# The router's gate moved into SoLU's down projection, with its product formed between the stages

## The chip, the cores and the metric

The kernel runs on one core of a Trainium2 chip. The metric is the time of one execution on the device, in microseconds; the time of a kernel is the median of its runs.

## What is computed

Three layers one behind the other: attention within clusters (16 head-batches of 768 tokens, 64 wide), a SoLU layer (512 to 1024 and back, over 1536 tokens), and a mixture of eight experts of which each token takes one. The part around the change:

```python
def _moe_ref(x, w_in, w_out, g_ln):            # SoLU, 1536 tokens
    h = x @ w_in                               # 512 -> 1024
    sm = softmax(h)
    solu = h * sm
    ln = (solu - mu) / np.sqrt(var + 1e-06) * g_ln
    return (ln @ w_out).astype(np.float32)     # 1024 -> 512
...
def _moe2_ref(x, w_gate, w1, w2, capacity):    # w_gate: 512 x 8
    logits = x @ w_gate
    expert_idx = np.argmax(logits, axis=1)
    gate_w = softmax(logits)[np.arange(N), expert_idx]
    ...                                        # a token's place: how many before it chose the same expert
    y = relu(disp @ w1) @ w2                   # per expert, at most `capacity` rows
    out[i] = gate_w[i] * y[expert_idx[i], pos[i]]
```

## The kernel before

Three blocks follow each other, with a barrier of all engines between them: `attention`, `solu_block`, `experts`. Every wide product is made of three matmuls of values cut in a high and a low part (hi x hi, hi x lo, lo x hi); GpSimd cuts the weights and ScalarE and VectorE the activations. The order on each engine is written out by hand, and semaphores join them.

**End of attention (lines 800 to 808).** TensorE makes `up(0)` and `up(1)` of SoLU (24 matmuls of 512 columns each), turns the last pair of heads in two groups of three (`turn_x`), and turns tile 0's normalised rows (`turn_ln(0)`, eight transposes). W_in and W_out are loaded in pieces over the heads through `dense_raw`; GpSimd multiplies W_out by g and cuts it.

**SoLU (lines 842 to 1183).** 12 tiles of 128 tokens, called rounds here. In round i TensorE does `turn_ln(i)`, `up(i+2)` with `positions` after its first third, `turn_x2(i-1)` (four transposes of the finished row block, waiting for its eviction), and `down(i)`: 24 matmuls of 512 columns, with `gate(i-1)` (four fp32 matmuls with 8 columns) after half of them. ScalarE does `lnt_high(i)`, cuts x, takes the root, evicts the turned block (`x2t_out_of`), makes the exponentials `exps(i+2)`, evicts `x2` of tile i, and makes the router's exponentials (`gate_exps`). VectorE does `lnt_lo(i)`, `weight_rows` and `place_rows` of tile i-2, `normalise(i+1)` (which waits for the root on ScalarE before L115 and ends with ln in L120), `top(i+2)` and `pick_expert(i-1)`. GpSimd cuts x, sends tile i-5 to its places in HBM with an indirect DMA (`send`, L963), and cuts one piece of the first expert's weights. For the last two tiles `turn_ln` stands in the `down` of the tile before. `pos_ps` and the logits lie in one bank, x2 in another.

After the last `down` the block still has to evict, turn, gate, pick, position, place and send tile 11. GpSimd waits for all stores; then comes the barrier.

**Experts (lines 1186 to 1547).** SP loads the sorted rows of x (L1281), TensorE turns them (L1470) and makes up and down of each expert (L1477, L1517). W_out's and W_in's buffers serve as the second pair of weight buffers.

Of the kernel before, what the change touches and what calls it, by code (L numbers as in the profile page):

```python
# [5 lines left out]
F32 = mybir.dt.float32  # L6
F32R = mybir.dt.float32r
# [8 lines left out]
P = 128  # L16
# [13 lines left out]
def const_layout(n_clusters, n_experts, tiles_per_expert):  # L30

    at, out = 0, {}
    for name, width in (("identity", P), ("before", P), ("cluster_rank", n_clusters),
                        ("expert_rank", n_experts), ("tile_bit", n_experts * tiles_per_expert)):
        out[name] = (at, width)
        at += width
    return out, at


class SoluStart:  # L40
# [4 lines left out]
    def __init__(self, nc, sb, psum, sem, x_t, win, xs, ident):  # L45
# [13 lines left out]
        self.one_ps = [psum(f"one_ps{s}", [P, 512]) for s in range(2)]  # L59
# [34 lines left out]
    def normalise(self, dve, i, s, e_sb, z, ln):  # L94
# [17 lines left out]
        chain(V.tensor_scalar(root[:, 0:1], mv[:, 1:2], 1e-6, None, ALU.add))  # L112
        dve.wait_ge(self.root_done, i + 1)
# [9 lines left out]
    def up(self, pe, i, s, positions=None):  # L123
# [22 lines left out]
def attention(nc, a, x_t, win, wout, start, consts, const_at, x2_dram):  # L146
# [17 lines left out]

    with ExitStack() as ctx:
# [34 lines left out]
        g_col = sb("g_col", [P, a["g_ln"].shape[1]], F32)  # L200
        dense_raw = [sb(f"dense_raw{r}", [P, FF], F32) for r in range(2)]
        ident16 = sb("ident16", [P, P], BF16)
        empty_row = sb("empty_row", [P, DM + 2], F32)

        s_ps = start.h_ps
        t_ps = [start.lnt_ps[:, i, :] for i in range(2)]
        pv_ps, misc = start.one_ps
        misc16 = misc[:, :].bitcast(BF16)
        first_e, first_z = (dense_raw[r][:, :].rearrange("p (b n) -> p b n", n=512) for r in range(2))
# [15 lines left out]
        empty_set, filled = sem("empty_set"), sem("filled")  # L225
        cleared, cent_step, cent_sq, cent_tr, cent_ready, ident_cut = (
# [16 lines left out]
        def dense_piece(part, j):  # L243
# [4 lines left out]
            return wout[part][:, c:c + 2, :].rearrange("p c n -> p (c n)")  # L248
# [9 lines left out]
        def as_banks(x):  # L258
            return x.rearrange("p (a b) -> p a b", a=2)

# [15 lines left out]
        def _(sp):  # L276
# [38 lines left out]

            def load_dense(j):
# [12 lines left out]
            sp.dma_start(consts[:, :], a["consts"]).then_inc(const_in, 16)  # L329
# [12 lines left out]
            sp.dma_start(g_col[:, :], a["g_ln"]).then_inc(g_in, 16)  # L342
            for j in range(2):
                load_dense(j)
            sp.wait_ge(empty_set, 2)
            for h in range(HEADS):
# [1296 lines left out]
```

## Time and profile before

| | before |
|---|---|
| median of 3 runs | 660.6 us (660.54 to 662.52) |
| the profiled execution: time / span | 662.17 us / 660.4 us |
| TensorE busy | 622.7 us (94%) |
| VectorE busy | 445.8 us (68%) |
| ScalarE busy | 372.8 us (56%) |
| GpSimd busy | 276.9 us (42%) |
| mean granted TensorE clock | 0.979 |

Matmul records overlap (the end of one is later than the start of the next), so a stream of matmuls is costed from start to start. Attention lasts to about 285 us, SoLU to about 452, the experts to the end. A row of a timeline gives start, duration, engine, line, operation, tiles and count; what stands in brackets is the idle time of the engine just before it and what ended it.

### The profile page before, as it was taken

The numbers are of one execution on the slowest core, as the hardware profiler recorded it, in microseconds if no ns is written. First come the engines' busy times: TensorE is split into PE (matmuls) and PEld (weight loads), VectorE is DVE, ScalarE is ACT, GpSimd is POOL, SyncE is SP. The second block draws the span as 40 slices with busy tenths as digits, with TensorE's granted clock in tenths as the row PEclk, the third lists the DMA queues.
The fourth block names the chain that finished last, engine by engine and source line by source line (L and its number), as shares of the span: only waits on it lengthen the run. The fifth ranks groups of instructions, "written<-read, shape, count | busy, mean of one in ns | idle before, by whom it ended". The sixth has DMA issues, their size and how long they took to land. (4 is left out here: it accounts for less than half of the span.)

```text
span 660.4 us, 13116 instructions
## 1 busy us (share of the span) xinstructions
PE 622.7 (94%) x4591; PEld 557.6 (84%) x4591; DVE 445.8 (68%) x890; ACT 372.8 (56%) x778; POOL 276.9 (42%) x242
## 2 busy tenths in 40 slices
PE   6999999999999999989999999863999999999994
PEld 4899999999999999868778888753998989988993
DVE  4688888888888898477777657731655626656620
ACT  2688888888888899423323342221555535555530
POOL 4547776777878777547343111011022010120111
PEclk9799999999999999999999999995999999999998
DMA  6677676767576740066000000005886456766400
GB/s 155 182 183 196 165 197 153 207 159 185 154 190 161 193 98 1 1 210 236 17 16 32 16 16 17 33 32 190 307 268 217 148 196 204 248 223 211 145 22 13
DMA packets 45062, 92.45 MB, mean 140 GB/s; under 512 B 10558, under 2 KB 12734, under 8 KB 44992
## 3 DMA queue, kind: packets, MB, share of 16 engines
q1 hardware_dynamic: 42112, 85.21, 44.2%
q0 software_dynamic: 2880, 6.31, 2.6%
q8 instruction: 43, 0.70, 0.5%
q14 instruction: 27, 0.22, 0.1%
HBM read 53.71 MB, written 18.91 MB: 110 GB/s over the span
## 5 line engine op out<-in xcount | busy, mean ns | idle before, releaser
L594 DVE TENSOR_TENSOR p_lo<-lnt_ps,p_hi 128x384 f16<-128x384 f32 x192 | 103.9, 549 | 21.6 <-ACT p_hi L461 20.0
L461 ACT ACTIVATE p_hi<-lnt_ps 128x384 f16<-128x384 f32 x192 | 91.7, 489 | 34.5 <-PE lnt_ps L713 33.5
L589 DVE TENSOR_REDUCE neg_max<-h_ps 128x1 f32<-128x768 f32 x96 | 91.3, 951 | 18.8 <-PE h_ps L702 18.7
L1314 POOL DMA_INDIRECT out<-x_t,info x24 | 26.7, 1111 | 176.8 <-ACT x_t L1323 132.0
L726 PE MATMUL one_ps<-v_cut,p_hi 128*128 128x192 bf16 x576 | 95.4, 246 | 0.7 <-ACT pv_sb L461 0.7
L702 PE MATMUL h_ps<-KK,QQ 128*128 128x384 f32 x384 | 92.1, 363 | 2.3 <-DMA KK<-mask_rows 2.3
L713 PE MATMUL lnt_ps<-consts,p_exp 128*128 128x128 f32 x576 | 92.1, 280 | 1.2 <-DVE p_lo L594 0.2
L485 ACT ACTIVATE p_exp<-h_ps,neg_max 128x768 f32<-128x768 f32 x96 | 86.6, 902 | 5.4 <-DVE neg_max L589 5.4
L729 PE MATMUL one_ps<-v_cut,p_lo 128*128 128x128 bf16 x576 | 79.5, 219 | 0.0
L713 PEld LDWEIGHTS lnt_ps<-consts,p_exp 128*128 128x128 f32 x576 | 69.2, 147 | 11.2 <-issue 3.7
L702 PEld LDWEIGHTS h_ps<-KK,QQ 128*128 128x128 f32 x384 | 63.5, 192 | 2.4 <-issue 2.4
L726 PEld LDWEIGHTS one_ps<-v_cut,p_hi 128*128 128x128 f16 x576 | 58.4, 101 | 1.1 <-DVE p_lo L594 1.1
L729 PEld LDWEIGHTS one_ps<-v_cut,p_lo 128*128 128x128 f16 x576 | 54.8, 98 | 0.8
L376 POOL TENSOR_TENSOR qk_lo<-qk,qk_hi 128x768 fp32r<-128x768 f32 x16 | 29.1, 1816 | 57.5 <-ACT qk_hi L461 54.4
L73 POOL TENSOR_TENSOR xs_lo<-x_t,xs_hi 128x512 fp32r<-128x512 f32 x12 | 15.4, 1286 | 60.5 <-ACT xs_hi L68 60.5
L1477 PE MATMUL eh_ps<-exs_hi,w_hi 128*128 128x256 f32 (+1 forms) x128 | 38.7, 302 | 1.4 <-DVEq L1246 1.4
L1477 PE MATMUL eh_ps<-exs_lo,w_hi 128*128 128x256 f32 (+1 forms) x128 | 38.5, 301 | 0.0
L1477 PE MATMUL eh_ps<-exs_hi,w_lo 128*128 128x256 f32 (+1 forms) x128 | 38.5, 301 | 0.0
L1323 ACT ACTIVATE x_t<-ey_ps,info 128x512 f32<-128x512 f32 x16 | 11.0, 688 | 48.5 <-PE ey_ps L1517 48.5
L1131 PE MATMUL one_ps<-w_out_hi,lnt_hi 128*128 128x512 f32 x88 | 36.6, 416 | 0.0
L1477 PE MATMUL eh_ps<-exs_hi,w_in_lo 128*128 128x256 f32 x128 | 36.0, 281 | 0.0
L1477 PE MATMUL eh_ps<-exs_lo,w_in_hi 128*128 128x256 f32 x128 | 36.0, 281 | 0.0
(209 smaller groups left out, 1580.5 us busy)
## 6 DMA issues: line engine op xcount, KB each, us to landing
w_raw<-in_w SPq DMA_DIRECT2D x40, 512.0 KB, 4.9
x_t<-in_w SPq DMA_DIRECT2D x24, 512.0 KB, 4.6
x_sorted<-empty_row SPq DMA_DIRECT2D x24, 257.0 KB, 5.6
QQ<-qk_hi SPq DMA_DIRECT2D x32, 192.0 KB, 3.2
KK<-qk_hi SPq DMA_DIRECT2D x32, 192.0 KB, 3.9
x_t<-x_sorted SPq DMA_DIRECT2D x24, 256.0 KB, 4.7
qk<-in_qT SPq DMA_DIRECT2D x16, 192.0 KB, 4.5
qk<-in_kT SPq DMA_DIRECT2D x16, 192.0 KB, 4.6
```

Of the source, the lines that this page charges most:

```text
L376: Gp.tensor_tensor(qk_lo[:, :], qk[s][:, :], qk_hi[:, :], ALU.subtract).then_inc(lo_cut, 1)
L461: return nc.scalar.activation(out, in_, ACT.Copy, **kw)
L485: nc.scalar.activation(as_banks(p_exp[g % PX][:, :]), both(s_ps[g % 2]), ACT.Exp, bias=neg_max[:, g % PB:g % PB + 1], accum_out=denom[h % ...
L589: V.tensor_reduce(neg_max[:, g % PB:g % PB + 1], both(s_ps[g % 2]), AX.XY, ALU.max, negate=True).then_inc(max_done, 1)
L594: V.tensor_tensor(p_lo[g % PB][:, TH * i:TH * (i + 1), :], t_ps[i][:, 0:HALF].rearrange("p (k q) -> p k q", q=P), p_hi[g % PB][:, TH * i:T ...
L702: ins = mm(s_ps[g % 2][:, i, 0:HALF], QQ[s][:, j, P * t:P * (t + 1)], KK[s][:, j, HALF * i:HALF * (i + 1)], start=j == 0, stop=j == 1)
L713: ins = nc.tensor.transpose(t_ps[i][:, P * k:P * (k + 1)], p_exp[g % PX][:, P * kt:P * (kt + 1)], ident)
L726: return mm(pv_ps[:, 0:3 * D], p_hi[g % PB][:, kt, :], vc[:, kt, :], start=kt == 0, stop=kt == T - 1)
L729: return mm(pv_ps[:, D:3 * D], p_lo[g % PB][:, kt, :], vc[:, kt, D:3 * D], start=False, stop=False)
L1131: ins = mm(x2_ps[:, :], x[:, c, :], wout[w][:, c, :], start=n == 0, stop=n == 3 * FC - 1)
L1314: nc.gpsimd.indirect_dma_start(a["out"], bass.IndirectOffsetOnAxis(ap=info[:, g, 0:1].bitcast(U32), axis=0), y[b][:, :], None, bounds_chec ...
L1477: ins = mm(out, w1[e % 2][wp][:, c, P * f:P * (f + 1)], xs[xp][:, 0:n_tiles, c, :], start=n == 0, stop=n == 3 * KC - 1)
```

## The change

Logits are `ln @ (w_out @ w_gate)`. `w_out_t` (the host's transposed copy, 2 MB) is loaded in eight pieces: five into a tile of its own, on SP's queue behind the moves of heads 4, 6, 8, 10 and 12; three into the Q and K buffers when the heads are done with them. `fold` makes the 1024 x 8 product on TensorE, 32 fp32 matmuls with 8 moving columns, between the last two groups of `turn_x` and before `turn_ln(0)`. VectorE multiplies it by g and cuts it at the start of SoLU, into eight columns ahead of W_out, whose rows become 520 wide. `down` becomes 48 matmuls of 260 columns into two banks; `turn_x2`, `x2t_out_of` and `gate` go. `pick_expert` reads the logits from the evicted row block. It moves ahead of `lnt_lo`; `place_rows` moves into `normalise`, at the wait for the root; both now serve tile i-1. `positions` serves tile i-1, after two thirds of `up`, and writes to the bank of `lnt_ps`. GpSimd sends tile i-4. The last two tiles write their rows to `h_ps`; the last `down` makes its first half, with the logits, before its second. Behind it TensorE does 16 matmuls whose result nobody reads. SP loads the first two row blocks of the experts inside SoLU's block, as soon as the stores are done. The triangle of `positions` leaves `consts` and is loaded at the start of SoLU.

```diff
@@ SoluStart.normalise, SoluStart.up
         chain(V.tensor_scalar(root[:, 0:1], mv[:, 1:2], 1e-6, None, ALU.add))
+        if meanwhile is not None:
+            meanwhile()
         dve.wait_ge(self.root_done, i + 1)
...
             if n == 2:
+                if positions is not None:
+                    positions(i - 3)
                 pe.wait_ge(self.xs_lo_done, i + 1)
-            if n == 1 and positions is not None:
-                positions(i - 4)
@@ attention
+                if h >= 4 and h % 2 == 0 and (h - 4) // 2 < OWN:
+                    load_wout_t((h - 4) // 2)
...
+            for moved in (lg_full, hi_cut, lo_cut):
+                sp.wait_ge(moved, HEADS)
+            for f in range(OWN, FC):
+                load_wout_t(f)
...
+            def fold(f):
+                for c in range(KC):
+                    mm(fold_ps[:, f, :], wout_t_piece(f, c), w_gate[:, c, :], start=c == 0,
+                       stop=c == KC - 1)
...
-            for i in range(2):
-                turn_x(HEADS // 2 - 1, i)
+            turn_x(HEADS // 2 - 1, 0)
+            pe.wait_ge(gate_in, 16)
+            pe.wait_ge(wout_t_in, 16 * (FC + 1))
+            pe.wait_ge(pv_out, G)
+            for f in range(3):
+                fold(f)
+            turn_x(HEADS // 2 - 1, 1)
+            for f in range(3, FC):
+                fold(f)
             pe.wait_ge(lo_done, 2 * G)
             start.turn_ln(pe, 0, first_ln)
@@ solu_block: SP, GpSimd
+            for s in range(2):
+                sp.wait_ge(stored[s], 16 * (NT // 2))
+            for g in range(X_AHEAD):
+                sp.dma_start(x_in[g][:, :], x2_dram[P * g:P * (g + 1), 0:DM]).then_inc(x_here[g], 16)
...
-                if i >= 5:
-                    send(i - 5)
+                if i >= 4:
+                    send(i - 4)
@@ solu_block: ScalarE
+            def last_x2_out(s):
+                halves = x2[s][:, 0:WIDE].rearrange("p (b n) -> p b n", b=2)
+                act.wait_ge(last_half, 1)
+                nc.scalar.activation(halves[:, 0, :], x2_bank(NT - 1)[:, 0, :], ACT.Copy).then_inc(x2_out, 1)
+                gate_exps(NT - 1, s)
+                act.wait_ge(x2_full, NT)
+                nc.scalar.activation(halves[:, 1, :], x2_bank(NT - 1)[:, 1, :], ACT.Copy).then_inc(last_rest, 1)
@@ solu_block: VectorE
             def slot(i, s, n):
+                routed = not below(i, 1)
+                if routed and not turned_early(i):
+                    pick_expert(i - 1, 1 - s)
                 dve.wait_ge(lnt_hi_done, i + 1)
                 V.tensor_tensor(lnt_of(i)[1][:, :, :], lnt_ps[:, :, :].rearrange("p a (c t) -> p (a c) t", c=4),
                                 lnt_of(i)[0][:, :, :], ALU.subtract).then_inc(lnt_lo_done, 1)
-                if not below(i, 2):
-                    weight_rows(i - 2, s, n - 1)
-                    place_rows(i - 2, s)
+                if routed and not turned_early(i):
+                    weight_rows(i - 1, 1 - s)
                 if exists(i + 1):
-                    start.normalise(dve, i + 1, 1 - s, e_sb[:, :, :], z[:, :, :], ln[:, :, :])
+                    early = routed and not turned_early(i)
+                    start.normalise(dve, i + 1, 1 - s, e_sb[:, :, :], z[:, :, :], ln[:, :, :],
+                                    (lambda: place_rows(i - 1, 1 - s)) if early else None)
...
+            V.tensor_tensor(folded[:, :, :], fold_ps, g_col[:, :].unsqueeze(2).to_broadcast([P, FC, E]),
+                            ALU.mult).then_inc(fold_step, 1)
...
+            dve.wait_ge(tri_in, 16)
+            V.tensor_copy(tri16[:, :], tri[:, :]).then_inc(constants, 1)
@@ solu_block: TensorE
+            def turn_ln(i):
+                if not below(i, 2) and not at(i, NT - 1):
+                    pe.wait_ge(pos_read, i - 1)
+                start.turn_ln(pe, i, ln)
...
                     for x, w in ((hi, 0), (hi, 1), (lo, 0)):
-                        ins = mm(x2_ps[:, :], x[:, c, :], wout[w][:, c, :], start=n == 0, stop=n == 3 * FC - 1)
+                        for b in range(2):
+                            ins = mm(x2_bank(i)[:, b, :], x[:, c, :], wout[w][:, c, HALF * b:HALF * (b + 1)],
+                                     start=n == 0, stop=n == 3 * FC - 1)
...
+            def last_down():
+                pe.wait_ge(lnt_lo_done, NT)
+                for b in range(2):
+                    for c in range(FC):
+                        if b == 0 and c == FC // 2:
+                            positions(i - 1)
+                        if b == 1 and c == FC - 2:
+                            positions(i)
...
+                if at(i, NT - 3):
+                    pe.wait_ge(x2_out, i + 1)
+                elif not turned_early(i):
+                    pe.wait_ge(lnt_lo_done, i + 2)
...
+            for i in range(AWAKE_BETWEEN):
+                mm(lnt_ps[:, i % 2, :], wout[0][:, 0, 0:P], wout[0][:, 1, 8:520], start=True, stop=True)
```

## Rows read from the trace of the kernel before

**Rows 1.** Busy time by stretch: TensorE, weight loads, VectorE, ScalarE, GpSimd; clock, DMA share, GB/s.
```profile
30.00:240.00 210.00, 208.79 (x2040) 197.08 (x2039) 186.49 (x350) 184.90 (x439) 159.03 (x140) 1.00 0.67 176
```

**Rows 2.** TensorE's timeline at the end of attention: start, duration, engine, line, operation.
```profile
281.97 0.49 PE L749 MATMUL one_ps<-consts,x_rows 128*128 128x128 f32 x3
...
283.79 1.07 PE L142 MATMUL lnt_ps<-consts,dense_raw 128*128 128x128 f32 x8 [0.20 <-DVE dense_raw L120]
```

**Rows 3.** TensorE's timeline in SoLU: turn_ln, turn_x2, down, gate.
```profile
297.46 1.09 PE L142 MATMUL lnt_ps<-consts,ln 128*128 128x128 f32 x8 [0.76 <-DVE ln L120]
...
304.06 0.60 PE L1140 MATMUL one_ps<-consts,x 128*128 128x128 f32 x4
...
304.72 0.39 PE L1131 MATMUL one_ps<-w_out_lo,lnt_hi 128*128 128x512 f32 x1
...
307.29 0.95 PE L1148 MATMUL one_ps<-w_gate,x2t 128*128 128x8 f32 x8
308.10 0.48 PE L1131 MATMUL one_ps<-w_out_hi,lnt_hi 128*128 128x512 f32 x1
...
311.00 1.03 PE L142 MATMUL lnt_ps<-consts,ln 128*128 128x128 f32 x8
...
325.48 1.04 PE L142 MATMUL lnt_ps<-consts,ln 128*128 128x128 f32 x8
...
393.27 1.03 PE L142 MATMUL lnt_ps<-consts,ln 128*128 128x128 f32 x8
...
406.68 1.04 PE L142 MATMUL lnt_ps<-consts,ln 128*128 128x128 f32 x8
```

**Rows 4.** TensorE's timeline in the experts: first and last of 96 matmuls of 256 columns.
```profile
483.29 0.28 PE L1477 MATMUL eh_ps<-exs_hi,w_in_hi 128*128 128x256 f32 x1
...
494.53 0.28 PE L1477 MATMUL eh_ps<-exs_hi,w_in_lo 128*128 128x256 f32 x1
```

**Rows 5.** VectorE's timeline in the round that begins at 393.27.
```profile
395.40 1.22 DVE L1083 TENSOR_TENSOR lnt_lo<-lnt_ps,lnt_hi 128x1024 fp32r<-128x1024 f32 x1 [3.41 <-ACT lnt_hi L1007]
396.54 0.14 DVE L1062 COPY x<-number 128x1 int32<-128x1 int32 x1
...
397.71 0.15 DVE L104 TENSOR_SCALAR den<-den 128x1 f32<-128x1 f32 x1
...
401.70 0.22 DVE L115 SCALAR_TENSOR_TENSOR root<-root 128x1 f32<-128x1 f32 x1 [0.57 <-ACT root L87]
...
402.34 0.81 DVE L120 TENSOR_SCALAR ln<-z,mv,root 128x1024 f32<-128x1024 f32 x1
```

**Rows 6.** ScalarE's timeline at the end of that round.
```profile
404.44 1.12 ACT L80 ACTIVATE e_sb<-h_ps,neg_top 128x1024 f32<-128x1024 f32 x1 [2.36 <-DVE neg_top L91]
...
406.88 0.60 ACT L1032 ACTIVATE x<-one_ps 128x512 f32<-128x512 f32 x1 [1.23 <-PE one_ps L1131]
...
407.75 1.02 ACT L1007 ACTIVATE lnt_hi<-lnt_ps 128x1024 fp32r<-128x1024 f32 x1
```

**Rows 7.** Timeline of all engines around 308, VectorE and GpSimd.
```profile
307.79 2.97 DVE L120 TENSOR_SCALAR ln<-z,mv,root 128x1024 f32<-128x1024 f32 x1
307.82 2.39 POOL L978 TENSOR_TENSOR w_lo<-w_raw,w_hi 128x1024 fp32r<-128x1024 f32 x1
```

**Rows 8.** Timeline of all engines between SoLU and the experts.
```profile
445.91 0.22 DVE L1078 SCALAR_TENSOR_TENSOR r_place<-r_pos,r_base,r_over 128x1 int32<-128x1 f32 x1
...
446.99 0.98 POOL L963 DMA_INDIRECT x_sorted<-x,r_place  x1 [3.35 <-DVE r_place L1078]
452.04 1.76 SPq L1281 DMA_DIRECT2D x_t<-x_sorted  x4
...
454.95 1.97 PE L1470 MATMUL ext_ps<-consts,x_t 128*128 128x128 f32 x8 [10.03 <-DMA x_t<-x_sorted]
```

**Rows 9.** The block's closing line by source: GpSimd's branch after the last store (min/median/max ns, when).
```profile
L852 POOLq COMPARE_BRANCH  x1: 41/41/41, 450.6 to 450.6; - x1
```

**Rows 10.** Busy time in one slice, columns as in rows 1.
```profile
444.00:445.00 1.00, 0.27 (x4) 0.18 (x4) 0.70 (x6) 0.31 (x2) 0.00 (x0) 0.81 0.69 263
```

More of the change, by code:

```diff
@@ L143, in turn_ln, with attention @@
         ins.then_inc(self.lnt_full, 1)
-def attention(nc, a, x_t, win, wout, start, consts, const_at, x2_dram):
+def attention(nc, a, x_t, win, wout, g_col, start, consts, const_at, x2_dram):
     qT, kT, v_rows, cent = a["qT"], a["kT"], a["v"], a["cent"]
@@ L1090, in slot @@
                 if exists(i + 2):
                     start.top(dve, i + 2, s)
-                if not below(i, 1):
-                    pick_expert(i - 1)
+                if at(i, NT - 2):
+                    pick_expert(i - 1, 1 - s)
+                elif at(i, NT - 1):
+                    weight_rows(i - 2, s)
+                    place_rows(i - 2, s)
+                    pick_expert(i - 1, 1 - s)
+                    weight_rows(i - 1, 1 - s)
+                    place_rows(i - 1, 1 - s)
@@ L1098, in _ @@
+            V.tensor_copy(tri16[:, :], tri[:, :]).then_inc(constants, 1)
             tiles_of(dve, NT, slot)
-            for i in range(NT - 2, NT):
-                weight_rows_of = i % 2
-                if i == NT - 1:
-                    pick_expert(i)
-                weight_rows(i, weight_rows_of, i // 2)
-                place_rows(i, weight_rows_of)
+            pick_expert(NT - 1, (NT - 1) % 2)
+            weight_rows(NT - 1, (NT - 1) % 2)
+            place_rows(NT - 1, (NT - 1) % 2)
@@ L1169, in slot, with experts @@
                 if not below(i, 1) and not turned_early(i):
-                    start.turn_ln(pe, i, ln)
+                    turn_ln(i)
                 if exists(i + 2):
-                    start.up(pe, i + 2, s, positions if not below(i, 2) else None)
-                else:
+                    start.up(pe, i + 2, s, positions if not below(i, 1) else None)
+                elif at(i, NT - 1):
                     positions(i - 2)
-                if not below(i, 1):
-                    turn_x2(i - 1, 1 - s)
+                    last_down()
+                    return
                 down(i)
             tiles_of(pe, NT, slot)
-            positions(NT - 2)
-            turn_x2(NT - 1, (NT - 1) % 2)
-            gate(NT - 1)
-            positions(NT - 1)
-def experts(nc, a, info, mask, x2_dram, weights, raw, spare, x_in, y, consts, const_at, tiles_per_expert):
+            for i in range(AWAKE_BETWEEN):
+                mm(lnt_ps[:, i % 2, :], wout[0][:, 0, 0:P], wout[0][:, 1, 8:520], start=True, stop=True)
+def experts(nc, a, info, mask, x2_dram, weights, raw, spare, x_in, x_here, y, consts, const_at, tiles_per_expert):
     E, DM, FF = a["w1"].shape
@@ L1222, in experts @@
         w_hi, w_lo = sem("w_hi"), sem("w_lo")
-        x_here = [sem(f"x_here{b}") for b in range(XB)]
         info_here = [sem(f"info_here{b}") for b in range(XB)]
@@ L1288, in load_info @@
                              ).then_inc(info_here[b], 16)
-            for g in range(XB):
+            for g in range(X_AHEAD, XB):
                 load_x(g)
@@ L1628 @@
         "w_out": moe_w_out,
+        "w_out_t": moe_w_out.T,
         "g_ln": moe_g_ln.reshape(-1, P).T,
```

222 lines of the change are left out of this document (125 added, 97 removed).

## The prediction

> **What bounds the kernel now.** I read the page's busy shares first, then busy time by stretch, then TensorE's timeline in the stretches that the change touches, and the other engines' timelines only where TensorE waits. In attention TensorE is busy 208.79 of 210 us at the full clock [rows 1], and in SoLU the pieces of a round follow one another on it with no idle time in their rows [rows 3], so there a microsecond taken from or given to TensorE is one of the run. Two stretches are different. At the end of attention TensorE shows small holes [rows 2]. Between SoLU and the experts it waits for a chain of small steps and two DMAs: the experts' first transpose starts at 454.95, after 10.03 us idle that a DMA ended [rows 8]. The experts' stage behind that is TensorE work end to end in the chain that ended last, and the change leaves its matmuls alone.
>
> **The product with the gate (fold): +5.3 us.** 32 fp32 matmuls with 8 moving columns are put into TensorE's queue between the last two groups of turn_x and before turn_ln(0). The nearest rows are the old gate's: four such matmuls (8 records) take 308.10 − 307.29 = 0.81 us [rows 3], so 32 take 6.48. Holes there: from 281.97 to 283.79 are 1.82 us [rows 2], in which six transposes need some 0.65 (turn_x2's four take 0.43, below); 1.17 us can hide matmuls and 5.3 cannot. VectorE and ScalarE have nothing of their own for that time: their next work stands behind the stage's end, which waits for turn_ln(0). Bounds: 6.5 (nothing hidden) and 3.2 (if a matmul cost 0.06).
>
> The transposed W_out itself is 2 MB of loads over the heads. TensorE hardly waits there with the DMA engines at 0.67 [rows 1]; 2 MB in 210 us add 10 GB/s to 176. I cost it at nothing; the cover is the head of lead with which Q and K are loaded, and without it each of the five early loads would push a head by at most its issue, some 0.5 us. On SP's queue they stand behind the moves of that head, and the last three pieces behind all of them. The w_gate load in the prologue and the narrower load of consts go together: 0, at most 0.5.
>
> **First round of SoLU: 0.** VectorE now folds in g (three small operations) and waits for a load of the triangle. That load stands where w_gate's stood on SP. Its landing delays lnt_lo(0) by perhaps 0.5 us, but ln(1) ended late before because VectorE's operations waited for GpSimd's weight cuts (below), and those start when they did. Bounds: 0 and +1.
>
> **One round of SoLU on TensorE: 13.41 to 12.25 us.** A round runs from turn_ln to turn_ln, 393.27 to 406.68 = 13.41 us. From 304.72 to 307.29 are eleven matmuls of 512 columns, 0.2336 each. Removed: turn_x2, 304.72 − 304.06 − 0.234 = 0.43 with the slow restart behind it, and gate, 308.10 − 307.29 = 0.81, for whose restart I take 0.08 (together 1.32) [rows 3]. Changed: down's 24 matmuls of 512 columns, 5.61, become 48 of 260. No row has 260 columns; the experts' 256-wide ones go from 483.29 to 494.53 in 95 steps, 0.1183 each [rows 4], and with the slope between 256 and 512 columns, (0.2336 − 0.1183)/256 = 0.00045 us a column, 260 cost 0.120: 48 x 0.120 = 5.77. So 13.41 − 1.32 + 0.16 = 12.25. Bounds for a 260-wide one: 0.117 (half of the wide one) and 0.125: −0.15 and +0.24 us a round.
>
> Whether TensorE still sets the round is the real question. The other loop is lnt_lo, normalise, ln, top, exps, eviction of x2, lnt_high, lnt_lo. Now: 395.40 to the end of exps at 404.44 + 1.12 = 405.56 is 10.2 [rows 5, 6], eviction 0.60, gate_exps and lnt_high until 408.77 from 406.88: 1.9. That is 12.1 of 13.41. After: the weight and place steps before normalise, 396.54 to 397.71 = 1.17 [rows 5], leave only the weight's third, −0.8; place_rows goes into the hole of 0.57 before L115 that ACT's root leaves, and sticks out by 0.3; gate_exps leaves the path, −0.4; pick_expert now stands ahead of lnt_lo, but runs while ACT makes lnt_high (about 0.95 against 1.02): +0.05. That gives 11.3, under 12.25, so 1 us of cover for all that moved. If it is gone, each round is longer by the excess.
>
> positions, moved a third later, waits for pick_expert and lnt_lo of its round: TensorE reaches it 4.6 us into the round, lnt_lo ends 2.13 + 1.14 = 3.3 into it [rows 3, 5]. Only in round 1, where the loop comes late from the stage's start, I expect 0.6 us of waiting. turn_ln's new wait for pos_read is met a round earlier.
>
> Rounds 1 to 8 took 406.68 − 297.46 = 109.22 before [rows 3]. After: 8 x 12.25 + 0.6 + 0.2 = 98.8. **−10.4 us.** In this sum the early rounds lose their excess (109.22 − 8 x 13.41 = 1.9 us), which came from VectorE standing behind GpSimd: ln's L120 took 2.97 us in place of 0.81 while GpSimd's subtraction ran [rows 5, 7]. After the change GpSimd sends a tile after place_rows, which now stands inside normalise, and cuts weights after the send; so the cut starts when ln is nearly through. This is what the Trainium skill, SBUF — State Buffer, section SBUF: two separate sides, calls an exclusive lock on the port pair that the two engines share; the trace agrees (2.97 against 0.81). By that rule the cuts still meet VectorE wherever they come to lie, which is rival 2.
>
> **The tail: −9.1 us.** Before, from turn_ln(9) at 406.68 to the last send at 446.99 are 40.31 us [rows 3, 8]. After, counted from turn_ln(9): turn_ln(10) comes after 36 of down's 48 matmuls, 12.25 − 1.44 = 10.8. From a turn to the start of lnt_lo is 2.13 (393.27 to 395.40), lnt_lo 1.14: down(10) can start at 14.1; it no longer waits for positions and turn_x2. Normalise and ln take 397.71 to 403.15 = 5.44 [rows 5]: turn_ln(11) at 19.6, down(11) at 22.9. VectorE then needs weight and place of tile 9, 1.17, and pick of tile 10, about 0.9 (six small operations at the rate of those eight): positions(10), in down(11) after 12 matmuls, waits until 25.0. The first half ends 25.2 + 1.44 = 26.65; it holds the logits, so the expert of tile 11 is picked under the second half, 24 x 0.120 and positions(11): 29.7. Evicting half a row block, some 0.45 of the 0.60 [rows 6], and the 0.86 from VectorE's last step to the send (446.13 to 446.99 [rows 8]) give 31.2. 40.31 − 31.2 = 9.1. Bounds 7.5 and 10: what is late next is VectorE's small steps, 0.2 us each.
>
> **Loading x early: −1.4 us.** GpSimd sees the last store at 450.6 [rows 9]; SP issues the load of x at 452.04, after the barrier between the stages [rows 8]. SP now issues it itself on that store: 1.4 us sooner, and 454.95 − 1.4 = 453.55 is still behind the barrier. Bounds 0.9 and 1.7.
>
> **The 16 matmuls that keep TensorE awake: 0.** They run 16 x 0.234 = 3.7 us behind the last down; x arrives 8 us behind it (31.2 − 29.7, 3.6 from send to store and 2.9 from SP's issue to TensorE's start [rows 8, 9]), so some 4 us stay idle. Now the clock fell within 444 to 445, a slice in which TensorE still had 0.27 us of small work [rows 10]. I expect it to fall here too, only later, and the experts' first microseconds at the lower of the two levels, as now. Both ends: −2.2 (the half-speed start gone: eight transposes and some fifteen matmuls at twice their time) and +0.5.
>
> Strided W_out rows (520 in place of 512) for copies and moving reads: 0, at most +1.
>
> **Sum:** +5.3 + 0 − 10.4 − 9.1 − 1.4 = −15.6. The profiled execution took 662.17 us (span 660.4 and 1.8 around it): 646.6. It lies 1.6 above the median of the runs, 660.6, which so goes to **645.0**.
>
> **Rivals.** 1. The clock holds through the gap, or collisions vanish altogether: 643. For it: the added matmuls halve the idle time. Against: 4 us stay idle.
>
> 2. The weight cuts still meet VectorE in rounds 0 to 4. With 1 us of cover, each meeting of 2.2 us [rows 7] costs a round about 1: four of them, 649. For it: the lock is plain in the trace; against: the order place, send, cut.
>
> 3. Slower: the loop through VectorE and ScalarE becomes the round. positions waits for pick_expert, which waits for the eviction, which waits for exps on ACT's queue; place_rows inside normalise waits for positions; so a late eviction comes back a round later in ln. The second round, in which this loop was late, took 14.48 us (311.00 to 325.48 [rows 3]). If each of the nine rounds took that, 9 x 2.2 = 20 us: 665. It decides from a loop of 14.0 us on (15.6 over nine rounds above 12.25); I count 11.3, so little speaks for it.
>
> 4. Slower: a matmul has a fixed price. Twelve tiles have 288 more of them. At the end of the rows, 0.101 us for a record of 8 columns [rows 3], nearly all of it fixed, they cost some 28 us: 673. It decides from 54 ns each (15.6/288). The 256-wide rows leave 2 x 0.1183 − 0.2336 = 3 ns, and they are far nearer. The Trainium skill, TensorE: Matmul & The Clock Gate, section Back-to-back issue gap, speaks for this rival: it gives 81 ns a matmul at 128 columns and 131 at 512 in a sustained stream; a straight line through these has 64 ns fixed, by which the time would be 663.4, an estimate. The trace does not agree (0.1183 and 0.2336).
>
> 5. It doesn't do what it says: fold or the new waits eat the gain and nothing measurable is left, 660. Only a mix of 2 and 3 gives this.
>
> **How the numbers follow.** Forecast 0.64 (642.5 to 648), rival 1 0.12, rival 2 0.15, rival 3 0.05, rival 4 0.02, rival 5 0.02. The unknown costs reach about −3.5 and +5 from the forecast; with rivals 1 and 2 the range is 641 to 650.5. Faster by over 0.3% (about what a measurement here can tell from no change): 0.64 + 0.12 + 0.15 = 0.91, and 0.01 of rival 3 where it stays small: 0.92; within 0.3%: 0.02 (rival 5); slower: 0.06 (the rest of 3, and 4).
>
> **What would show it right or wrong.** Right: TensorE's gap between turn_x and turn_ln(0) filled with fold and the next stage 5 us later; turn_ln to turn_ln 12.25 us in rounds 5 to 8, without idle time; L120 near 0.81 in rounds 2 to 4; the last send some 31 us after turn_ln(9); SP's load of x before the barrier. Wrong: idle time before positions or turn_ln in each round (rival 3), pairs of 260-wide matmuls slower than 0.24 us (4), L120 at 2 to 3 us (2), the experts' first matmuls at the full clock (1).

## The result, and the profile after

The changed kernel takes 652.33 us (median of four executions, 650.86 to 653.15) where the kernel before takes 661.07 (660.54 to 662.52, taken beside it): a ratio of 0.9862, with a 95% interval from 0.9837 to 0.9887. That is 8.7 us faster, 1.4%. The forecast was 645.0 with a range from 641.0 to 650.5: the sign was right, and the time lies above the range.

The profiled execution of the changed kernel took 650.86 us (span 649.1); that of the kernel before took 662.17 (span 660.4). The 11.3 us between the two spans lie as follows. "Start of attention" ends at the first product with V; the other borders are first matmuls on TensorE. turn_x(7,0) is the first of the last two groups of turn_x; the fold begins behind it.

| stretch | before | after | difference | predicted |
|---|---|---|---|---|
| start of attention | 28.08 | 26.75 | -1.33 | 0 |
| attention, up to turn_x(7,0) | 253.89 | 253.80 | -0.09 | 0 |
| turn_x(7,0) to up(2) (fold) | 3.41 | 11.65 | +8.24 | +5.3 |
| up(2) to turn_ln(1) | 12.08 | 11.86 | -0.22 | 0 |
| rounds 1 to 8 of SoLU | 109.22 | 101.31 | -7.91 | -10.4 |
| turn_ln(9) to the experts' first transpose | 48.27 | 37.86 | -10.41 | -10.5 |
| experts, to the end | 205.45 | 205.87 | +0.42 | 0 |

The first row is no part of the change: over the fourteen executions profiled for this study, that first product comes anywhere from 26.11 to 29.01 us, and the granted clock dips at other times in the first 25 us of each.

**The end of attention**, TensorE's timeline of the changed kernel (start, duration, engine, line, operation), which answers [rows 2]:

```profile
280.55 0.49 PE L790 MATMUL one_ps<-consts,x_rows 128*128 128x128 f32 x3
280.87 2.74 PE L803 MATMUL one_ps<-w_gate,wout_t 128*128 128x8 f32 x24
283.47 0.53 PE L790 MATMUL one_ps<-consts,x_rows 128*128 128x128 f32 x3
283.84 1.85 PE L803 MATMUL one_ps<-w_gate,wout_t 128*128 128x8 f32 x16
285.54 4.38 PE L803 MATMUL one_ps<-w_gate,qk 128*128 128x8 f32 x24
289.77 1.95 PE L144 MATMUL lnt_ps<-consts,dense_raw 128*128 128x128 f32 x8
292.20 2.62 PE L136 MATMUL h_ps<-w_in_hi,xs_hi 128*128 128x512 f32 x8 [0.48 <-PEq L168]
```

The first 24 records of the fold take 283.47 - 280.87 = 2.60 us, 0.108 each; the last 24, the same instructions on other tiles, take 289.77 - 285.54 = 4.23, 0.176 each. turn_ln(0) takes 1.95 where it took 1.07 [rows 2]. The busy time in slices of one microsecond says why (columns as in [rows 1]: PE, PEld, VectorE, ScalarE, GpSimd, then the granted clock, the DMA share and GB/s):

```profile
30.00:240.00 210.00, 208.77 (x2036) 197.04 (x2036) 186.56 (x351) 185.14 (x441) 158.67 (x140) 1.00 0.71 183
285.00:286.00 1.00, 1.00 (x12) 1.00 (x11) 0.00 (x0) 0.00 (x0) 0.00 (x0) 1.00 0.00 0
286.00:287.00 1.00, 1.00 (x9) 1.00 (x9) 0.00 (x0) 0.00 (x0) 0.00 (x0) 0.76 0.00 0
287.00:288.00 1.00, 1.00 (x6) 1.00 (x7) 0.00 (x0) 0.00 (x0) 0.00 (x0) 0.50 0.00 0
291.00:292.00 1.00, 0.72 (x4) 0.32 (x2) 0.00 (x0) 0.00 (x0) 0.00 (x0) 0.50 0.00 0
293.00:294.00 1.00, 1.00 (x5) 0.77 (x5) 0.11 (x1) 1.00 (x3) 0.00 (x0) 0.82 0.98 186
294.00:295.00 1.00, 1.00 (x6) 0.83 (x5) 0.88 (x2) 0.72 (x2) 0.00 (x0) 1.00 0.75 246
443.00:444.00 1.00, 0.77 (x5) 0.56 (x6) 0.00 (x0) 0.00 (x0) 0.13 (x1) 0.77 0.74 145
```

Attention (first line) is what it was. Then the granted clock falls from its upper level to the lower (0.50, 1.2 GHz) in the middle of the fold, at about 286.5, and returns only at 293.4, under up(2). TensorE's busy time is 1.00 of 1.00 us in the slices before the fall and in the one where it comes; only later, ahead of up(2), does it show holes (0.72 from 291 to 292). The last line is the gap between the stages: the clock falls there at about 443.5, as before [rows 10].

**SoLU's rounds**, TensorE's timeline, which answers [rows 3]:

```profile
304.06 1.03 PE L144 MATMUL lnt_ps<-consts,ln 128*128 128x128 f32 x8
...
309.78 0.17 PE L1262 MATMUL lnt_ps<-r_hot,tri 128*128 128x8 bf16 x1 [1.00 <-DVE lnt_lo L1165]
...
336.24 0.17 PE L1262 MATMUL lnt_ps<-r_hot,tri 128*128 128x8 bf16 x1 [0.91 <-DVE lnt_lo L1165]
...
380.81 1.04 PE L144 MATMUL lnt_ps<-consts,ln 128*128 128x128 f32 x8
...
385.35 0.18 PE L1262 MATMUL lnt_ps<-r_hot,tri 128*128 128x8 bf16 x1
...
387.32 0.40 PE L1230 MATMUL one_ps<-w_out_hi,lnt_hi 128*128 128x260 f32 x2
...
393.09 1.04 PE L144 MATMUL lnt_ps<-consts,ln 128*128 128x128 f32 x8
```

A late round takes 393.09 - 380.81 = 12.28 us without idle time; 12.25 was predicted. Its 48 matmuls of 260 columns take 393.09 - 387.32 = 5.77, as predicted. Rounds 1 to 3 take 13.46, 13.12 and 13.33: positions stands 1.00, 0.70 and 0.91 us for lnt_lo. VectorE's and GpSimd's timelines, from the end of round 2 into round 3, show what held lnt_lo, and answer [rows 7]; the last line is of round 4:

```profile
328.05 0.81 DVE L122 TENSOR_SCALAR ln<-z,mv,root 128x1024 f32<-128x1024 f32 x1
330.88 2.40 POOL L1057 TENSOR_TENSOR w_lo<-w_raw,w_hi 128x1024 fp32r<-128x1024 f32 x1
332.06 0.16 DVE L1128 TENSOR_REDUCE r_top<-x 128x1 f32<-128x8 f32 x1 [1.84 <-ACT x L1116]
332.26 1.05 DVE L1130 SCALAR_TENSOR_TENSOR r_ranked<-x,r_top,consts 128x8 f32<-128x8 f32 x1
333.34 0.16 DVE L1132 TENSOR_REDUCE r_best<-r_ranked 128x1 f32<-128x8 f32 x1
333.53 1.32 DVE L1134 TENSOR_SCALAR r_hot<-r_ranked,r_best 128x8 bf16<-128x8 f32 x1
333.54 1.29 POOL L73 TENSOR_TENSOR xs_lo<-x_t,xs_hi 128x512 fp32r<-128x512 f32 x1 [0.26 <-ACT xs_hi L68]
334.89 1.21 DVE L1165 TENSOR_TENSOR lnt_lo<-lnt_ps,lnt_hi 128x1024 fp32r<-128x1024 f32 x1
...
345.33 1.03 DVE L1130 SCALAR_TENSOR_TENSOR r_ranked<-x,r_top,consts 128x8 f32<-128x8 f32 x1
```

r_ranked, eight columns, ends at 333.31, GpSimd's subtraction of the weights at 333.28; r_hot ends at 334.85, GpSimd's next instruction, the cut of x, at 334.83. In rounds 4 and 5 r_ranked alone is held (1.03 and 1.02), and these rounds take 12.28 even so. From round 6 on each of the two takes 0.23.

**The tail**, all engines, which answers [rows 8]:

```profile
433.29 0.39 ACT L1088 ACTIVATE x<-h_ps 128x260 f32<-128x260 f32 x1 [2.58 <-DMA x_sorted<-x,r_place]
434.66 0.18 PE L1262 MATMUL one_ps<-r_hot,tri 128*128 128x8 bf16 x1 [0.47 <-DVE r_hot L1134]
437.04 0.97 POOL L1042 DMA_INDIRECT x_sorted<-x,r_place  x1 [3.39 <-DVE r_place L1157]
440.40 0.81 SPq L1029 DMA_DIRECT2D x_t<-x_sorted  x2
442.14 0.80 SPq L1379 DMA_DIRECT2D x_t<-x_sorted  x2
```

The last send starts 31.67 us behind turn_ln(9) (405.37), where it was 40.31; SP loads the first two tiles of x at 440.40, ahead of the barrier, behind which the other two are loaded at 442.14. The experts' first transpose starts at 443.23.

### The profile page after: what moved, and what is told of

Same layout as the page of the kernel before. It is cut to its first block, busy times and chain, and to the rows that moved or that the text cites. A ratio compares the mean times of both kernels' runs of the same rounds, so it can differ in the third digit from the quotient of the medians.

```text
span 649.1 us, 13550 instructions
## 1 busy us (share of the span) xinstructions
PE 622.9 (96%) x4815; PEld 571.4 (88%) x4815; DVE 444.3 (68%) x893; ACT 368.2 (57%) x767; POOL 280.2 (43%) x242
## 4 chain that ended last, share of the span: by engine, by line
PE 43%; DVE 6%; issue 2%; DMA 1%; ACT 1%; POOL 0%; ACTq 0%; DVEq 0%; POOLq 0%; SPq 0%
PE eh_ps L1575 15%; PE ey_ps L1615 14%; PE one_ps L1230 6%; PE h_ps L136 5%; PE ext_ps L1568 1%; PE lnt_ps L144 1%; DMA x_sorted<-x,r_place 1%; DVE ln L122 1%; DVE lnt_lo L1165 1%; DVE z L106 1%; DVE neg_top L91 1%; DVE r_ranked L1130 0%; DMA x_t<-x_sorted 0%; DVE stats L109 0%; POOL out L1412 0%
## 5 line engine op out<-in xcount | busy, mean ns | idle before, releaser
L635 DVE TENSOR_TENSOR p_lo<-lnt_ps,p_hi 128x384 f16<-128x384 f32 x192 | 104.0, 550 | 21.3 <-ACT p_hi L502 19.6
L1412 POOL DMA_INDIRECT out<-x_t,info x24 | 26.7, 1112 | 175.6 <-ACT x_t L1421 130.8
L743 PE MATMUL h_ps<-KK,QQ 128*128 128x384 f32 x384 | 90.6, 358 | 0.7 <-DMA KK<-mask_rows 0.7
L1042 POOL DMA_INDIRECT x_sorted<-x,r_place x12 | 15.2, 1270 | 71.0 <-DVE r_place L1157 71.0
L1575 PE MATMUL eh_ps<-exs_hi,w_in_hi 128*128 128x256 f32 x128 | 36.2, 283 | 0.0
```

The costliest lines, as they stand in the source:

```text
L635: V.tensor_tensor(p_lo[g % PB][:, TH * i:TH * (i + 1), :], t_ps[i][:, 0:HALF].rearrange("p (k q) -> p k q", q=P), p_hi[g % PB][:, TH * i:T ...
L743: ins = mm(s_ps[g % 2][:, i, 0:HALF], QQ[s][:, j, P * t:P * (t + 1)], KK[s][:, j, HALF * i:HALF * (i + 1)], start=j == 0, stop=j == 1)
L1575: ins = mm(out, w1[e % 2][wp][:, c, P * f:P * (f + 1)], xs[xp][:, 0:n_tiles, c, :], start=n == 0, stop=n == 3 * KC - 1)
```

## The experiments

Two suspicions come from these rows. **Theory C:** the fold's matmuls themselves bring the clock down. **Theory L:** GpSimd's weight cuts hold VectorE's pick_expert. Beside them three terms of the tail were tried. The fold has eight pieces of four matmuls; each matmul shows as two records. Times are medians where no single execution is named; each kernel ran beside the kernel before (661.4 to 662.0 us). "The end" is turn_x(7,0) to turn_ln(1): 15.49 us before, 23.51 in the profiled execution of the changed kernel.

**fold_twice.**

```diff
             for f in range(3, FC):
                 fold(f)
+            for f in range(FC):
+                fold(f)
```

> The whole fold (32 fp32 matmuls of 8 columns, 64 records) is computed a second time right behind the first; the values stay the same. Counted from the start of turn_x(7,0) to the first matmul of up(2), 11.65 us in the changed kernel. Theory C (the granted clock falls while TensorE issues these matmuls, and stays at half until dense work follows): the second fold runs at half, 64 x 0.18 = 11.7 us, stretch 23.3, time 652.3 + 11.7 = 664. Rival A (the fall in the one trace was an accident of that execution, the price is that of full clock): 64 x 0.114 = 7.3, stretch 19 or less, time 659.6, granted clock 1.00 throughout.

Measured: 666.07 us (ratio 1.0064, 1.0038 to 1.0090). The clock fell again, at 285.6, and stayed at half up to about 309.5. The second fold took 304.62 - 290.96 = 13.66 us, 0.2134 a record; turn_x(7,0) to up(2) took 26.33. Theory C holds, with a dearer price than it was given: twice the 0.108 of full clock. Rival A falls.

**fold_dense.**

```diff
+            pe.wait_ge(lo_done, 2 * G)
+
+            def dense():
+                for b in range(2):
+                    mm(start.lnt_ps[:, b, :], win[0][:, 0, 0:P], win[0][:, 1, 0:512], start=True, stop=True)
+
             for f in range(3):
                 fold(f)
+                dense()
             turn_x(HEADS // 2 - 1, 1)
             for f in range(3, FC):
                 fold(f)
-            pe.wait_ge(lo_done, 2 * G)
+                dense()
```

> Behind each of the eight pieces of the fold stand two matmuls of 512 columns that nothing reads (16 x 0.234 = 3.74 us of added work). Theory C: with them the granted clock stays at 1.00, the last 24 records go from 0.1825 to 0.114 (-1.64), turn_ln(0) from 1.95 to 1.07 (-0.88) and the first eight matmuls of up(2) from 2.62 to 2.08 (-0.54): stretch 11.65 + 3.74 - 1.64 - 0.88 = 12.9, time about 653. Rival B (the last three pieces are slow of themselves, because they read other tiles): 0.18 a record stays although the clock is high, stretch 15.4, time 656. Rival D (a fall at the end of attention, whatever follows): the dense matmuls too run at 0.47, stretch 19.

Measured: 657.42 us (0.9905, 0.9873 to 0.9937). The busy time in slices of the profiled execution:

```profile
290.00:291.00 1.00, 1.00 (x10) 0.91 (x9) 0.00 (x0) 0.00 (x0) 0.00 (x0) 1.00 0.00 0
292.00:293.00 1.00, 1.00 (x7) 0.90 (x5) 0.00 (x0) 0.00 (x0) 0.00 (x0) 0.50 0.00 0
```

Eight records take 0.81 us, 0.101 each, from 283.63 on, the sixth piece included, which reads one of the other tiles: rival B falls. But the clock fell all the same in this execution, at about 292.0, 8.7 us after the stretch began, and turn_x(7,0) to up(2) took 16.4 us, not 12.9: nearer to rival D, with a fall later than it had it. This was the longest of five executions (659.12). Two others took 653.27 and 653.75, the time that theory C gave, at a mean granted clock of 0.987 and 0.989 where the other three have 0.977 to 0.978; no trace shows the end of attention in them. So the dense matmuls put the fall off and did not always prevent it; whether they did in those two stays open.

**fold_early.** fold(0) to fold(4) run inside attention, ahead of a head's product with V, in columns of the same bank that this product leaves free:

```diff
         def weighted(g):
...
+                if t == 3 and h >= 6 and h % 2 == 0:
+                    f = (h - 6) // 2
...
+                    pe.wait_ge(wout_t_in[f], 16)
+                    fold(f)
```

> Five of the eight pieces of the fold run inside attention, one in each of heads 6, 8, 10, 12 and 14, ahead of a head's product with V; three stay at the end. Theory C: among attention's matmuls the clock stays, 40 x 0.10 = 4.1 us are added where TensorE is the bound; the end keeps 24 records at 0.114 or less, its clock falls later or not at all: stretch 11.65 to about 6, up(2) at full clock. Net 652.3 + 4.1 - 5.6 - 0.5 = 650.3. Rival H (attention has room, the pieces cost nothing there): 646. Rival W (the waits for loads inside a head push it): above 653.

Measured: 649.59 us (0.9812, 0.9785 to 0.9840), as theory C had it (650.3). Attention from the first product with V to turn_x(7,0) grew from 253.80 to 257.75, by 3.95, or 0.0988 a record; its clock stayed at 1.00. turn_x(7,0) to up(2) shrank to 4.94. The clock still fell once, at about 288.9, and up(2)'s first eight matmuls took 3.24 in place of 2.08 (seven_cuts' row below). Rivals H and W fall: in attention TensorE is the bound, and a record costs what its row says.

**cuts_in_step.**

```diff
-                if i >= 4:
-                    send(i - 4)
-                if i < PW:
-                    pool.wait_ge(raw_in[i % RAW], 16 * (i // RAW + 1))
+                j = i - 3
+                if 0 <= j < PW:
+                    pool.wait_ge(lnt_lo_done, j + 1)
+                    pool.wait_ge(raw_in[j % RAW], 16 * (j // RAW + 1))
...
+                if i >= 4:
+                    send(i - 4)
```

> GpSimd cuts one piece of the experts' weights in each of rounds 0 to 7, started when lnt_lo of that round is done, and sends a tile after the cut. Theory L (pick_expert's two operations stand still until GpSimd's running instruction ends, and lnt_lo stands behind them): rounds 1 to 3 go from 13.46, 13.12 and 13.33 to 12.28, positions waits for nothing, rows of r_ranked and r_hot are 0.23 in each round; -3.1 us, time about 649.2. Rival S (the loop through ScalarE and VectorE starts late from the stage's start and catches up over three rounds): rounds 1 to 3 stay within 0.2 of 13.3, time 652.3. Rival M (the cut now meets ln, 2.97 in place of 0.81 in eight rounds): rounds above 13, time 656 or more.

Measured: rounds 1 to 8 take 98.27 us where they took 101.31, -3.04; each is 12.28, the first 12.31. Five other kernels here with the rounds as in the changed kernel have 100.34 to 101.06, so the gain is 2.1 to 3.0; round 1 makes the difference (12.49 to 13.46). VectorE and TensorE in round 3 (lines are moved by two):

```profile
333.69 0.23 DVE L1132 SCALAR_TENSOR_TENSOR r_ranked<-x,r_top,consts 128x8 f32<-128x8 f32 x1
334.14 0.23 DVE L1136 TENSOR_SCALAR r_hot<-r_ranked,r_best 128x8 bf16<-128x8 f32 x1
```

Theory L holds, rivals S and M fall. Yet the total was 652.87 us (0.9871, 0.9852 to 0.9889), not 649.2. The end had taken 26.71 us in this execution in place of 23.51:

```profile
284.56 2.69 PE L803 MATMUL one_ps<-w_gate,wout_t 128*128 128x8 f32 x16
287.10 5.27 PE L803 MATMUL one_ps<-w_gate,qk 128*128 128x8 f32 x24
```

The clock was at half from about 285.4 to 299.0, 13.6 us, where it had been so for 6.8 in the profiled execution of the changed kernel. Three further kernels with this code unchanged (no_ahead, no_awake, delay) give 26.74, 26.76 and 26.74 for the end. So the end took 26.7 in four of the five profiled executions of this code, and the short 23.51 in the execution profiled first was luck; the total of cuts_in_step alone does not show its gain, its rounds do.

**seven_cuts.** cuts_in_step, and all of the fold but its last piece inside attention:

```diff
+                f = {(6, 3): 0, (8, 3): 1, (10, 3): 2, (12, 3): 3, (14, 3): 4, (15, 1): 5, (15, 3): 6}.get((h, t))
...
             turn_x(HEADS // 2 - 1, 0)
...
-            for f in range(3):
-                fold(f)
+            fold(FC - 1)
             turn_x(HEADS // 2 - 1, 1)
-            for f in range(3, FC):
-                fold(f)
```

> Seven of the eight pieces of the fold run inside attention (heads 6, 8, 10, 12, 14 and twice in 15), one is left at the end; GpSimd's weight cuts stand as in cuts_in_step. Theories C and L together: attention +7 x 0.79 = 5.5 us (five pieces lengthened it by 3.95), the end from turn_x(7,0) to up(2) 11.65 to about 3.6 because one piece fits into the holes and the sparse stretch is as short as in the kernel before, where the clock stayed; up(2) back to 5.55, rounds 1 to 3 -3.04: time 652.3 + 5.5 - 8.05 - 0.55 - 3.04 = 646.2. Rival (the clock falls all the same behind the last piece, as in fold_early): 647.5.

Measured: 644.01 us (643.75 to 644.30; ratio 0.9734, 0.9700 to 0.9769), faster than both kernels. The end of attention:

```profile
285.75 0.49 PE L799 MATMUL one_ps<-consts,x_rows 128*128 128x128 f32 x3
286.07 0.96 PE L812 MATMUL one_ps<-w_gate,qk 128*128 128x8 f32 x8
286.89 0.53 PE L799 MATMUL one_ps<-consts,x_rows 128*128 128x128 f32 x3
287.57 1.06 PE L144 MATMUL lnt_ps<-consts,dense_raw 128*128 128x128 f32 x8 [0.16 <-DVE dense_raw L122]
289.16 2.08 PE L136 MATMUL h_ps<-w_in_hi,xs_hi 128*128 128x512 f32 x8 [0.53 <-PEq L168]
```

From 285.75 to 289.16 are 3.41 us, to the hundredth what they were before [rows 2]: the one piece lies in holes that were there. The granted clock is 1.00 in every slice from 278 to 312. Attention grew by 259.39 - 253.80 = 5.59 (5.5 expected), and all eight rounds take 12.28. The time is 2.2 under the forecast of 646.2. That sum took the fold's 11.65 from the one execution with the short end (650.86) and started from the median 652.3; started from 650.86 it gives 644.7.

**burst.** seven_cuts with one piece computed eight times in a row, in the middle of attention, where no hole is near:

```diff
-                    fold(f)
+                    for _ in range(8 if f == 2 else 1):
+                        fold(f)
```

> seven_cuts with one piece of the fold computed eight times in a row in the middle of attention (head 10; 64 records of 8 columns, values unchanged), where TensorE has dense work before and behind it and no holes. Theory C (these matmuls themselves bring the clock down, in 3 to 6 us): in seven_cuts the clock was 1.00 there; here it falls to half some 4 to 6 us behind the first of them and takes a part of the next head with it; attention grows by 56 x 0.0988 = 5.5 us and by as much again or more from the half clock, 655 or more. Rival G (the holes at the end of attention are what the clock answers to, the 8-column matmuls only lengthen that stretch): clock 1.00 throughout, +5.5, 649.5.

Measured: 658.81 us in one execution. The 64 records and the slices around them:

```profile
193.61 10.89 PE L813 MATMUL one_ps<-w_gate,wout_t 128*128 128x8 f32 x64
```

```profile
194.00:196.00 2.00, 2.00 (x21) 2.00 (x20) 1.93 (x4) 1.18 (x3) 1.83 (x3) 1.00 1.00 249
196.00:198.00 2.00, 2.00 (x15) 2.00 (x14) 0.00 (x0) 0.00 (x0) 2.00 (x2) 0.66 0.39 92
204.00:206.00 2.00, 2.00 (x16) 1.96 (x16) 0.00 (x0) 0.00 (x0) 0.00 (x0) 0.50 0.00 0
210.00:212.00 2.00, 2.00 (x20) 1.99 (x19) 0.91 (x2) 1.33 (x4) 0.00 (x0) 0.92 0.41 92
```

The clock falls 3 us behind the first record and comes back at about 210.3, after nearly 6 us of attention's own matmuls at half (the 64 records end at 204.50). Attention takes 272.10 where it takes 259.39 in seven_cuts: +12.7, of which 56 x 0.0988 = 5.5 are the added records and 7.2 the clock. Theory C is shown where rival G has no holes to point to. Which property of these matmuls does it, their few columns, their type or the weight load that each brings, no run separates. The Trainium skill, TensorE: Matmul & The Clock Gate, section What's actually happening, says that the gate sets the clock by how busy TensorE has been lately. Here the profile's busy time is 2.00 of 2.00 us in the slice where the clock falls and in the one before it, so from the busy share the fall could not have been told.

**delay.** cuts_in_step with two reductions added on VectorE in each round:

```diff
                     pick_expert(i - 1, 1 - s)
+                    for w in range(2):
+                        V.tensor_reduce(waste[:, w:w + 1], z[:, :, :], AX.XY, ALU.max)
                 dve.wait_ge(lnt_hi_done, i + 1)
```

> cuts_in_step with two added reductions of 1024 columns (some 2.3 us together, their result unread) on VectorE ahead of lnt_lo in each round from round 1 to round 9. It measures the cover under TensorE's round. Theory L (a loop through lnt_lo, normalise, ln, top, exps, eviction and pick_expert that is somewhat shorter than the round; the prediction counted 11.3 us for it): with 2.3 more it is 13.6 and becomes the round: turn_ln to turn_ln 13.6, positions idle by about 1.3. If the loop is really 11.7: 14.0. Rival (TensorE's late use of positions absorbs 1.3 of it and nothing comes back a round later): 13.1 to 13.3.

Measured, one execution (660.59 us): rounds of 13.43, VectorE and TensorE in one of them:

```profile
388.72 2.34 DVE L1168 TENSOR_REDUCE waste<-z 128x1 f32<-128x1024 f32 x2
390.97 1.21 DVE L1170 TENSOR_TENSOR lnt_lo<-lnt_ps,lnt_hi 128x1024 fp32r<-128x1024 f32 x1
392.33 0.17 PE L1267 MATMUL lnt_ps<-r_hot,tri 128*128 128x8 bf16 x1 [1.05 <-DVE lnt_lo L1170]
```

The reductions take 390.97 - 388.72 = 2.25, so the loop without them is 13.43 - 2.25 = 11.18: the 11.3 of the prediction, and 1.1 us of cover. The rival (13.1 to 13.3) is near; six rounds in a row of 13.42 to 13.46, with 2.25 added, are what a loop of constant length gives.

**no_ahead and no_awake.** The changed kernel with one constant set to zero:

```diff
-X_AHEAD = 2
+X_AHEAD = 0
```

> The changed kernel with the load of x behind the barrier between the stages, as before the change; nothing else. Theory of the prediction: x comes 1.4 us later, from turn_ln(9) to the experts' first transpose 39.3 in place of 37.86, time 653.7. Rival (the barrier or the store's landing sets the time anyway): 37.9, 652.3.

Measured: 39.16 us from turn_ln(9) to the experts' first transpose in place of 37.86, +1.30 (654.77 us; 0.9897, 0.9855 to 0.9938). From the last send to that transpose, the part that holds the load, it is 7.53; the other kernels with the load ahead have 5.67 to 6.19 there (6.89 with 30 awake matmuls, below). So the load ahead is worth 1.3 to 1.9, and the term of -1.4 holds.

```diff
-AWAKE_BETWEEN = 16
+AWAKE_BETWEEN = 0
```

> The changed kernel without the 16 matmuls of 512 columns between SoLU and the experts. Theory of the prediction (they buy nothing: the clock falls in the gap anyway and the experts start at half): time from the experts' first transpose to the end within 0.5 of 205.9, granted clock half from about 439 to 450, time 652.3. Rival K (they shorten the stretch at half behind the gap): the end 1 to 2 us later, 654.

Measured: 653.93 us (0.9878, 0.9834 to 0.9922); from the experts' first transpose to the end 206.93, where the other executions with 16 have 205.62 to 206.91. Both numbers are what rival K expected (1.06 later, 654), but burst, with the 16, has 206.91 too, and the fold's scatter of 3 us covers the total; so it was repeated on seven_cuts, without and with nearly twice as many.

> seven_cuts without the 16 matmuls between the stages. Theory of the prediction (they buy nothing): 644.0. Rival K (they put off the fall of the clock and so shorten the experts' start at half): +0.7 to +1.5, 645.

> seven_cuts with 30 such matmuls in place of 16: 30 x 0.234 = 7.0 us, from 429.0 to 436.0, where x arrives at 436.2. Theory K2 (with the gap filled the clock does not fall, or falls later, and the experts start at full): up to -2.2 us, 641.8 to 643. Rival (the eight transposes and the waits behind them bring it down anyway): 644.0 and the clock half for some microseconds later in the experts' start.

Measured: 645.30 us without (0.9762, 0.9735 to 0.9790) and 645.12 with 30 (0.9754, 0.9733 to 0.9775) against 644.01 with 16. Without, the profiled execution has 205.59 from first transpose to end, 205.88 with 16: nothing in that stretch. Both medians without them are higher, by 1.6 and 1.3, as rival K had it, but the intervals overlap and no stretch shows a gain; so whether the 16 are worth anything stays open, and the forecast of 0 is neither shown nor refuted. With 30 the clock did hold into the experts, and the time was lost elsewhere: the barrier waits for these matmuls too (first transpose 38.85 us behind turn_ln(9) in place of 37.51), and in the profiled execution (647.88, the longest of four) TensorE, now early, stood for a tile of x, and the clock fell behind that wait:

```profile
455.60 0.66 PE L1574 MATMUL ext_ps<-consts,x_t 128*128 128x128 f32 x4 [2.56 <-DMA x_t<-x_sorted]
```

**whole_last.** seven_cuts with the last tile's down in one piece:

```diff
-                for b in range(2):
-                    n = 0
-                    for c in range(FC):
...
+                n = 0
+                for c in range(FC):
...
+                        for b in range(2):
...
+                positions(i)
```

> seven_cuts with the last tile's down in one piece, both halves of the columns matmul by matmul, and positions behind it: undoes the order in which the half with the logits comes first. Theory of the prediction's tail: pick, positions and place of the last tile (some 2 us from the eviction on) then stand behind all of down, not under its second half: from turn_ln(9) to the experts' first transpose 37.5 in seven_cuts, 39.3 here (+1.6 to +2.0), time 645.8. Rival (the eviction waits for an older store of its buffer anyway, and the half bought nothing): within 0.4 of 37.5.

Measured, one execution (646.12 us): 38.75 us from turn_ln(9) to the first transpose, +1.24. The last send comes 32.91 us behind turn_ln(9) in place of 31.76, +1.15; the other kernels with the split have 31.59 to 31.96, but for fold_dense and delay (32.53 and 32.73). So the half with the logits first does buy time, somewhat less than counted. With the split the eviction of that half waits for the store of an older tile from the same buffer (2.58 us idle in the row of the tail above, 2.69 in seven_cuts) and starts 28.02 us behind turn_ln(9); in one piece it waits for TensorE itself and starts at 29.17:

```profile
428.78 0.39 ACT L1094 ACTIVATE x<-h_ps 128x260 f32<-128x260 f32 x1 [3.83 <-PE h_ps L1251]
```

The store takes the rest of what the split could buy.

## Why the prediction was off

**Fold, the term that failed.** The prediction counted records at the price of one row, 0.101, taken from a short run of eight between matmuls of 512 columns, at full clock, less 1.17 us of holes: +5.3. The price is right as long as the clock stays (0.0988 to 0.108). The step that failed is the clock: the sum took it as staying at the upper level under the fold and gave no reason. What was not asked is what 64 of them in a row do to the clock, though the text asks after the clock in the gap between the stages. The bounds taken, 3.2 to 6.5, only varied the price at full clock; and the lower one does not follow from its own words (64 records at 0.06, less 1.17, are 2.7). With part of the fold at half clock the end grew by 8.0 us in the profiled execution (15.49 to 23.51) and by 11.2 in four others: 2.7 to 5.9 more than the sum had. No rival named this. burst shows the cause; seven_cuts shows that the stretch can keep its 3.41 us, at 5.59 in attention.

**Rounds 1 to 8, -10.4 against -7.91.** The steady round (12.25 against 12.28), the 260-wide matmuls and the loop's 11.3 (11.18 measured) were right; rivals 3 and 4 did not come. The step that failed is the 0.6 us of waiting in one round alone, which rests on "so the cut starts when ln is nearly through". That much came: ln takes 0.81 in rounds 1 to 4. But the cut then lasts into the next pick_expert, two of whose operations stand still until GpSimd's running instruction ends, and the change had moved pick_expert ahead of lnt_lo. Three rounds wait 2.6 in all. This is rival 2 with another victim. GpSimd's instructions meet pick_expert in five rounds, and the cover of 1.1 us decides what each meeting costs: in rounds 4 and 5 one operation is held by 0.8, and they cost nothing; in rounds 2 and 3 both are held, by 2.1 and 1.9 together, and these rounds are 0.84 and 1.05 longer than 12.28. The rule that the prediction cited (the Trainium skill, SBUF — State Buffer, section SBUF: two separate sides: the instruction that comes first holds the shared ports for its whole length) agrees with 333.31 and 333.28; the cuts would have had to be followed past ln, to the small operations too.

**The tail, -10.5 against -10.41.** The steps before the last eviction came as worked out (turn_ln(11) 19.62 us behind turn_ln(9), 19.6 predicted; positions(10) 24.91, predicted 25.0). The send came at 31.67 in place of 31.2, because positions(11) waited 0.47 us behind an eviction that waits for an older store, which the sum did not have (its own terms, 29.7 + 0.45 + 0.86, give 31.0, not 31.2); from the send to the transpose it is 6.19 where it was 7.96, -1.77 in place of -1.4. That the total came so near, -10.41, is in part luck: two small errors of opposite sign. no_ahead (+1.30) and whole_last (+1.24) confirm the parts that were tried.

**Awake matmuls, loads of the turned W_out, W_out's wider rows:** 0, 0 and 0 to 1 were predicted; the clock in the gap fell as foretold, and what the awake matmuls are worth stays open; attention is unchanged at a DMA share of 0.71 in place of 0.67, the experts take 0.42 more. The last number is within what executions of one code differ by (205.6 to 206.9), so it was not followed.

**Together:** the fold's 2.7 and the rounds' 2.5 in the profiled execution lift 645.0 to 650.2; a fold of 5.9 and rounds of 2.1 and 1.5, as in no_ahead and no_awake, lift it to 653.0 and 652.4. The measured 652.33 lies between. The cases were thus not independent enough: the range took rival 2 in whole and left no room for a fold that costs more than its full-clock bound.

## What to carry to other kernels

A run of many small matmuls is priced with the clock that it will leave, not only with its own rows: spread them among dense work in pieces, or let them fill holes that are there anyway. When a change moves a short operation ahead of a long one on VectorE, follow GpSimd's instructions across the new place, however small the operation is. A saving of a few microseconds is better judged by its own stretch in the trace than by the total, when another stretch of the same kernel scatters by 3 us.

## What was not expected of the hardware

- The granted clock fell to its lower level while TensorE's busy share was 1.00: 3 us behind the first of 64 fp32 records of 8 columns inside dense work (burst, one execution). Such a record costs 0.099 to 0.108 us at the upper level and 0.213 at the lower.
- How long it stayed down differed between executions of the same code: 6.8 us in one, 13.6 in four, with 3.2 us between the times of that stretch. In the first 25 us of an execution the dips of the clock come at other times too, and the first product with V moved by up to 2.9 us.
- With sixteen dense matmuls of 512 columns among the pieces the fall came 8.7 us behind the start of the stretch in the profiled execution (fold_dense); two of the five executions were some 4 to 6 us shorter than the others, with a higher mean clock.
- VectorE operations of 8 columns took 0.98 to 1.42 us in place of 0.23 and ended within 0.03 us of GpSimd's running instruction, while a reduction of 8 columns (r_top, 0.16), in the midst of GpSimd's subtraction, was not held.
